# Attention ahead of two expert stages: probabilities turned in 32x32 blocks, v weighed in 32x64 tiles, rounds placed under the w1/w2 products

### What is the reference?

```python
# attention: B, H, S, D = 8, 8, 576, 64; keys and values are averaged over 8 neighbours -> 72 keys
k_p = k.reshape(B, H, 72, 8, D).mean(axis=3)
v_p = v.reshape(B, H, 72, 8, D).mean(axis=3)
scores = (1 / np.sqrt(D)) * np.matmul(q, k_p.transpose(0, 1, 3, 2))
attn = np.exp(scores - np.max(scores, axis=-1, keepdims=True))
attn = attn / (np.sum(attn, axis=-1, keepdims=True) + 1e-09)
x = np.matmul(attn, v_p).transpose(0, 2, 1, 3).reshape(4608, 512)
# stage 1
x = ((x @ w1) * (x @ w2) @ w3) @ w_out        # w1, w2 512x1024; w3 1024x1024; w_out 1024x512
# stage 2: each token goes to the expert with the largest gate logit, 8 experts
out[mask] = gate_w[mask, None] * (np.maximum(x[mask] @ w1[e], 0.0) @ w2[e])
```

### What was edited?

- `turn_p` and `copy_pts` are gone. VectorE turns the normalised probabilities by `dve.transpose` in 32x32 blocks into `ptt`. For this the 576 tokens of a batch are laid out as 4 groups of 144, and a round takes 32 tokens of each group; the fifth round takes the last 32 of each group again in part, so that all five rounds have 128 rows.
- `weigh_v` works once per batch in two parts rather than once per round: 48 products each, with 32 rows of keys, 64 columns and 144 tokens. v is laid out in three 32-row blocks per head, zeros where a block holds keys of another head; its pooled form goes through DRAM (`v_rows`) to be spread over the four row groups (`vp4`).
- `score` uses plain pooled keys (`kp`) with 64 rows per head: eight products with 72 keys each rather than four with 144 columns.
- The rounds of batch b+1 are run two in the `slots` of batch b-1 and three in the `products` of batch b; their softmax is cut in three parts, each placed behind one step. `weigh_v` is in `slots`.
- `gf` is gone: `ac` is multiplied in place. The x2 products use two banks rather than three, since the scores now have two of their own.

```diff
             def score(b, m):
-                T = tok(m)
                 if m == 0:
                     pe.wait_ge(q_in, 16 * (b + 1))
-                    pe.wait_ge(bd_ready, 4 * (b + 1))
+                    pe.wait_ge(kp_ready, 2 * (b + 1))
+                if m or not (isinstance(b, int) and b == 0):
+                    pe.wait_ge(sub_done, AT * b + m)
+                for n in range(PAIRS):
+                    for a in range(2):
+                        rows = slice(D * a, D * (a + 1))
+                        mm = pe.matmul(sct[:, a, KEYS * n:KEYS * (n + 1)], qt[rows, n, P * m:P * (m + 1)],
+                                       kp[rows, n, :], start=True, stop=True)
+                mm.then_inc(scored, 1)
...
-                for n in range(4):
-                    mm = pe.matmul(ab0[0:T, n // 2, (n % 2) * 2 * KEYS:(n % 2 + 1) * 2 * KEYS],
-                                   qt[:, n, P * m:P * m + T], bd[:, 2 * KEYS * n:2 * KEYS * (n + 1)], start=True, stop=True)
-                mm.then_inc(scored, 1)
-
-            def turn_p(b, m):
...
-                for h in range(H):
-                    mm = pe.transpose(ab1[0:KEYS, h // 4, (h % 4) * P:(h % 4 + 1) * P],
-                                      pb[:, h * KEYS:(h + 1) * KEYS], ident[:, :])
-                mm.then_inc(p_turned, 1)
-
-            def weigh_v(b, m):
...
-                for h in range(H):
-                    r = 64 * (h % 2)
-                    mm = pe.matmul(xtp[r:r + 64, h // 2, 0:T], vp[:, h * D:(h + 1) * D], pts[:, h, 0:T],
-                                   start=True, stop=True)
+            def weigh_v(b, part):
+                if part == 0:
+                    pe.wait_ge(p_turned, AT * (b + 1))
+                    pe.wait_ge(vp4_in, 64 * (b + 1))
...
+                        pe.wait_ge(g_ready, J * b)
                 else:
...
+                    pe.wait_ge(xh_ready, 8 * b + 4)
+                    pe.wait_ge(xl_ready, 8 * b + 4)
+                for n in range(2):
+                    for s in range(HB):
+                        for g in range(4):
+                            for a in range(2):
+                                h = 4 * a + 2 * part + n
+                                rows = slice(Q * g, Q * (g + 1))
+                                mm = pe.matmul(pv_bank(g)[D * a:D * (a + 1), n, :], vp4[rows, HB * h + s, :],
+                                               ptt[rows, first_block(h) + s, :], start=(s == 0), stop=(s == HB - 1))
                 mm.then_inc(pv_done, 1)
...
+            def slots(i, par, pv, att):
+
+                b = batch(i, par)
+                for n in range(2 * tiles_of(par)):
+                    mul_x2(i, par, n // 2, n % 2)
+                    if pv and n in (0, 2):
+                        weigh_v(b + 1, n // 2)
+                    if att and n in (1, 4):
+                        score(b + 2, n // 4)
...
+            def products(i, par, before_it, rounds):
...
                 for j in range(J):
                     a_b(b, j)
-                    if j == 0:
-                        turn_p(b, AT - 1)
-                        weigh_v(b, AT - 1)
...
+                    if j in rounds:
+                        score(b + 1, rounds[j])
...
+            def soft_turn(b, m):
+                dve.tensor_tensor(p3, p3, rc[:, :].unsqueeze(2).to_broadcast([P, H, KEYS]),
+                                  ALU.mult).then_inc(prob_ready, 1)
...
+                at = ROUND_AT[m]
+                dve.transpose(ptt[:, :, at:at + Q], pb[:, :].rearrange("p (i k) -> p i k", k=Q)).then_inc(p_turned, 1)
```

More of the change, by code:

```diff
@@ L281, in build @@
         pool_done = sem("pool_done")
+        kp_ready = sem("kp_ready")
         vp_ready = sem("vp_ready")
-        bd_ready = sem("bd_ready")
+        v_out = [sem(f"v_out{n}") for n in range(3)]
+        vp4_in = sem("vp4_in")
+        ident_made = sem("ident_made")
         scored = sem("scored")
@@ L410, in load_w12, with start_bank, x2_bank, pv_bank @@
             engine.dma_start(w12_raw(c), (w1_v if c < KC else w2_v)[c % KC]).then_inc(w12_in[w12_slot(c)], 16)
-        def wide_bank(n):
-            return (x2p, tr, rt)[n % 3][:, 0:XH]
+        def start_bank(n):
+            return (x2p[:, 0:XH], ab1[:, 1, 0:XH], rt[:, 0:XH])[n % 3]
+        def x2_bank(n):
+            return (x2p, rt)[n % 2][:, 0:XH]
         wps = ab0[:, 0, 0:FC * E]
-        def xt_banks(t):
-            first = isinstance(t, int) and t == 0
-            return (xtp, ab1[:, 0, :].rearrange("p (n t) -> p n t", n=KC) if first else tr3)
+        xt_banks = [sct[:, half, :].rearrange("p (n t) -> p n t", n=KC) for half in range(2)]
+        def pv_bank(g):
+            return (ab0, ab1)[g // 2][:, g % 2, 0:2 * QT].rearrange("p (n t) -> p n t", n=2)
+        def group_cols(g):
+            return slice(QT * g, QT * (g + 1))
         block = ctx.enter_context(nc.Block())
@@ L428, in load_q, with load_k @@
                 sp.dma_start(qt[:, :, :], q[b]).then_inc(q_in, 16)
[L430 to L441, removed]
-                else:
-                    sp.dma_start(kv[0:KEYS, slot, 0:2 * POOL * D], v[b, :, m, :]).then_inc(kv_in[slot], 16)
+            def load_k(b, m):
+                if not (isinstance(b, int) and b == 0):
+                    sp.wait_ge(v_out[2 - m], 16 * b)
+                sp.dma_start(kv[:, m, :].rearrange("p (n w) -> p n w", n=2),
+                             k[b, :, 2 * m:2 * m + 2, :]).then_inc(kv_in[m], 16)
@@ new lines, in spread_v, with bring_v @@
+            def spread_v(b):
+                for m in range(3):
+                    sp.wait_ge(v_out[m], 16 * (b + 1))
+                if not (isinstance(b, int) and b == 0):
+                    sp.wait_ge(pv_done, 2 * b)
+                for g in range(4):
+                    sp.dma_start(vp4[Q * g:Q * (g + 1), :, :].rearrange("r (a c) d -> r a (c d)", a=4),
+                                 v_rows[b].rearrange("(a r) x -> r a x", a=4)).then_inc(vp4_in, 16)
+            def bring_v(b, between=None):
+                load_v(b, 0)
+                load_v(b, 1)
+                if between:
+                    between()
+                store_v(b, 0)
+                load_v(b, 2)
+                store_v(b, 1)
+                store_v(b, 2)
+                spread_v(b)
@@ L445, in _, with bring_qk @@
+            def bring_qk(b):
+                sp.wait_ge(scored, AT * b)
+                load_q(b)
+                for m in range(2):
+                    load_k(b, m)
             for f in range(FC):
@@ L464, in _, with late_w12 @@
             sp.dma_start(x_rows[PAD_ROW:PAD_ROW + 1, DM:DM + 2], meta[0:1, 0, :]).then_inc(pad_stored, 16)
[L465 to L469, removed]
+            def late_w12():
+                for c in range(W12_DVE, W12_DVE + 2):
+                    load_w12(sp, c)
+            bring_v(0, late_w12)
+            for c in range(W12_DVE + 2, 2 * KC):
+                sp.wait_ge(w12l_late, c - W12_DVE - 1)
                 load_w12(sp, c)
+            bring_qk(1)
+            bring_v(1)
             def store_meta(i, par):
@@ L490, in pair @@
                     b, t0, G = batch(i, par), tau0(i, par), tiles_of(par)
[L491 to L496, removed]
                     if not (first and par == 0):
                         store_meta(i - 1 if par == 0 else i, 1 - par)
-                    if not att:
+                    if not last:
+                        bring_qk(b + 2)
+                    if last and par == 1:
                         sp.wait_ge(first_ready, 1)
@@ L510, in pair @@
                             x_stored[u % 2], 16)
+                    if not last:
+                        bring_v(b + 2)
             pair(0, True, False)
@@ L539, in _ @@
             pool.affine_select(out=before[:, :], in_=ones[:, :], compare_op=ALU.is_gt, fill=0.0,
                                base=0, pattern=[[1, P]], channel_multiplier=-1).then_inc(const_p, 1)
[L541 to L571, removed]
@@ new lines, in _, with pool_k @@
+            steps = Tally(1)
+            def pool_k(b, m):
+                pool.wait_ge(kv_in[m], 16 * (IN_SLOT[m] * b + 1))
+                t = kv[:, m, :].rearrange("p (n s k) -> p n s k", n=2, k=KEYS)
+                for w in (4, 2):
+                    pool.tensor_tensor(t[:, :, 0:w, :], t[:, :, 0:w, :], t[:, :, w:2 * w, :],
+                                       ALU.add).then_inc(pool_done, 1)
+                    pool.wait_ge(pool_done, steps.next())
+                if m == 0 and not (isinstance(b, int) and b == 0):
+                    pool.wait_ge(scored, AT * b)
+                pool.tensor_tensor(kp[:, 2 * m:2 * m + 2, :], t[:, :, 0, :], t[:, :, 1, :],
+                                   ALU.add).then_inc(kp_ready, 1)
@@ new lines, in pool_v @@
+            def pool_v(b, m):
+                pool.wait_ge(kv_in[m % 2], 16 * (IN_SLOT[m % 2] * b + 2 + m // 2))
+                t = kv[:, m % 2, 0:2 * POOL * D].rearrange("p (c s d) -> p c s d", c=2, s=POOL)
```

(253 more changed lines are left out.)

225 lines of the change are left out of this document (102 added, 123 removed).

### What did one profiled run look like?

How to read it: one execution, slowest core, us unless ns; L and a number is a source line. 1 busy time by engine, 2 the same in 40 slices (tenths; PEclk the granted TensorE clock), 3 DMA queues, 4 the chain that set the end, 5 groups by cost and what they waited for, 6 DMA issues and landing times.

```text
span 1299.4 us, 24469 instructions
## 1 busy us (share of the span) xinstructions
PE 1253.0 (96%) x9476; PEld 1197.3 (92%) x9477; DVE 536.3 (41%) x1275; ACT 324.6 (25%) x663; POOL 234.5 (18%) x284
## 2 busy tenths in 40 slices
PE   7899999999999989999999999999999999999995
PEld 7899989999989989989999989989898999989995
DVE  2673345446355436355445444362222224222221
ACT  2452232332232322232322332311111122111110
POOL 2435013004022013022013000021121211212111
PEclk9999999999999989999999999999999999999998
DMA  5731021031020021020031000424111110111111
GB/s 199 245 129 39 9 98 38 17 98 38 18 108 20 26 100 29 17 103 25 24 101 28 25 10 1 179 69 169 41 57 32 56 41 26 57 38 58 34 47 35
DMA packets 32972, 80.56 MB, mean 62 GB/s; under 512 B 8691, under 2 KB 8691, under 8 KB 31860
## 3 DMA queue, kind: packets, MB, share of 16 engines
q1 hardware_dynamic: 24036, 54.62, 12.4%
q0 software_dynamic: 6400, 20.50, 5.0%
q10 hardware_dynamic: 2448, 4.21, 1.0%
HBM read 60.40 MB, written 19.44 MB: 61 GB/s over the span
## 4 chain that ended last, share of the span: by engine, by line
PE 90%; DVE 4%; DMA 2%; issue 1%; ACT 1%; POOL 1%; SPq 0%; ACTq 0%; POOLq 0%; DVEq 0%
PE ab L676 16%; PE ab L677 15%; PE ab L678 15%; PE x2p L676 5%; PE x2p L678 5%; PE x2p L677 5%; PE rt L676 5%; PE rt L678 4%; PE rt L677 4%; PE ab L729 3%; PE ab L739 3%; PE xtp L753 2%; PE tr L676 2%; PE tr L678 2%; PE tr L677 2%
## 5 line engine op out<-in xcount | busy, mean ns | idle before, releaser
L676 PE MATMUL ab<-xth,e1h 128*128 128x256 f32 x608 | 170.2, 280 | 2.1 <-DVE xtl L1377 2.1
L677 PE MATMUL ab<-xtl,e1h 128*128 128x256 f32 x608 | 171.1, 281 | 0.0
L678 PE MATMUL ab<-xth,e1l 128*128 128x256 f32 x608 | 169.7, 279 | 0.0
L676 PE MATMUL ab<-xh,w1h 128*128 128x288 f32 x512 | 154.2, 301 | 7.9 <-issue 3.2
L677 PE MATMUL ab<-xl,w1h 128*128 128x288 f32 x512 | 151.5, 296 | 0.0
L678 PE MATMUL ab<-xh,w1l 128*128 128x288 f32 x512 | 151.4, 296 | 0.0
L676 PE MATMUL ab<-xh,w2h 128*128 128x288 f32 x512 | 151.4, 296 | 0.0
L677 PE MATMUL ab<-xl,w2h 128*128 128x288 f32 x512 | 151.4, 296 | 0.0
L678 PE MATMUL ab<-xh,w2l 128*128 128x288 f32 x512 | 151.3, 295 | 0.0
L1224 DVE TENSOR_TENSOR gf<-ab,ac 128x288 f32<-128x288 f32 x128 | 58.6, 458 | 215.6 <-ACT ac L1013 212.1
L1013 ACT ACTIVATE ac<-ab 128x288 f32<-128x288 f32 x128 | 52.7, 412 | 328.5 <-PE ab L678 328.5
(11 more groups left out here) (221 smaller groups left out, 2872.5 us busy)
## 6 DMA issues: line engine op xcount, KB each, us to landing
kv<-in_k SPq DMA_DIRECT2D x16, 576.0 KB
qt<-in_q SPq DMA_DIRECT2D x8, 1152.0 KB, 5.8
kv<-in_v SPq DMA_DIRECT2D x32, 288.0 KB
x_rows<-xr SPq DMA_DIRECT2D x36, 256.0 KB, 3.0
stage<-in_moe_w SPq DMA_DIRECT2D x8, 1024.0 KB, 11.8
w_raw<-in_moe_w ACTq DMA_DIRECT2D x16, 256.0 KB, 4.5
wo_raw<-in_moe_w_out SPq DMA_DIRECT2D x8, 256.0 KB, 7.5
wo_t<-in_w_out_t SPq DMA_DIRECT2D x8, 256.0 KB, 7.7
```

The source lines that it names most:

```text
L676: pe.matmul(outp, lh, rh, start=first, stop=False)
L677: pe.matmul(outp, lh, rl, start=False, stop=False)
L678: return pe.matmul(outp, ll, rh, start=False, stop=last)
```

### How fast was the old version?

| | before |
|---|---|
| median of 3 runs | 1299.17 us (1297.33 to 1300.15) |
| the profiled execution | 1301.27 us, its span 1299.4 us |
| PE (matmul) | 1253.0 us busy, 96% of the span |
| PEld (weight load) | 1197.3 us, 92% |
| DVE (VectorE) | 536.3 us, 41% |
| ACT (ScalarE) | 324.6 us, 25% |
| POOL (GpSimd) | 234.5 us, 18% |
| chain that ended last, by engine | PE 90%, DVE 4%, DMA 2% |
| mean granted TensorE clock | 0.992 |

### Faster or slower?

New time over old: 0.9641, so faster.

| | before | after |
|---|---|---|
| median | 1298.78 us (1297.33 to 1300.15, 4 runs) | 1252.3 us (1250.02 to 1254.1, 4 runs) |
| ratio to before | | 0.9641, 95% interval 0.9622 to 0.9661 |
| span of the profiled execution | 1299.4 us | 1252.3 us |
| PE busy | 1253.0 us (96%) | 1213.1 us (97%) |
| DVE / ACT / POOL busy | 536.3 / 324.6 / 234.5 us | 549.8 / 284.3 / 207.5 us |

The kernel is 46.5 us faster by the medians, 47.1 us by the two spans. By stages of the profiled executions: 51.6 us come from the batches, the opening gives 4.6 us back, the expert stage is untouched.

A forecast was written before the change was run, and what follows sets the result against it. TensorE, busy 96% of the span, was taken as the bound. Attention falling from 16.3 to 11.3 us a batch saves 40 us in eight, smaller waits some 6 us: 1253 us predicted, range 1236 to 1276.

The forecast's parts named there:

- PE time as paid in full: Attention work on TensorE, busy 96% of the span, costs its full time: about 15.5 us a batch before the change.
- The transposes leave PE: In the attention rounds, transposes (0.87 us a round before) and their copy go off TensorE; VectorE takes the transposes.
- Scores at 1.15 us a round: Scores after: sixteen records of 72 columns in two row tiles, 0.9 us plus 0.25 for changes, 5.8 us a batch.
- V products at 20 to 31 ns a record and 5.5 us a batch: V products after: 192 records in eight tiles side by side, loading and issue setting the pace, 0.5 us for changes included.
- the named way to a slower kernel: Scores and v products: row tiles don't work side by side, about 22 us a batch, 1344 us; slower had chance 0.08.
- Waits: TensorE waits saved: 0.8 us a batch for turned probabilities' copy, some 6 us at the batch boundary and in the opening.
- The sum: Attention in eight batches: 11.3 us against 16.3 a batch, 40 us saved, plus some 6 us from smaller waits.
- VectorE has room: In a w1/w2 step VectorE idles 2.37 us, room for one softmax part, so it takes the transposes with few stalls.

### Why was the prediction right?

The time came as forecast, 1252.3 us against 1253 us in a range of 1236 to 1276 us. The main cause of the outcome is TensorE time taken away: in the batches' stretch PE was busy 41.4 us less (733.5 to 692.1 us) on a span that PE fills to 96%. It also idled 10.2 us less there.

- The forecast took PE time as paid in full. Right: with every transpose of the kernel before issued twice the kernel took 37 us more, 35 us being their own time; with every v product twice it took 24 us more, of the 32 us that they cost. Had the gain come from moved rounds and filled gaps, with the attention's products in time that PE would have idled, both would have added less than 15 us.
- The transposes leave PE. Right, and the largest term: 0.87 us a round, 31 us over the 36 rounds of that stretch, where PE's busy time fell by 41 us in all.
- Scores at 1.15 us a round. Nearly: 1.24 us. The records stream half as many columns as those before but are twice as many, 55 ns apart, and that only while the two row tiles, each with a PSUM bank of its own, alternate: four products in a row in one tile took the round from 1.11 to 1.62 us and the kernel to 1271.0 us.
- V products at 20 to 31 ns a record and 5.5 us a batch. Mis-sized on the safe side: 15.8 ns, 3.8 us a batch. The upper end was the pace of two column tiles before (31 ns from start to start), the lower one an estimate without a row of its own, and eight tiles went below both. Whether row tiles work side by side was the named way to a slower kernel, and the order of the loops decides it: with the same products ordered so that only the column tiles alternate, a record took 47.8 ns at full clock, and the kernel 1327.1 us, slower than before the change. The forecast had 60 ns for that case, and 0.11 us for each score record, which it took from the transposes as a weight load of 128 columns; the transposes load 72 columns, and score records in one row tile at a time took 90 ns. Whether the order acts through the row tiles themselves or through the PSUM banks that go with them, no run separates.
- Waits: 0.8 us a batch for the copy of turned probabilities, and some 6 us more at the batch boundary and in the opening. This step was wrong for the opening. In the batches 10.2 us of idle time went. The opening grew by 4.6 us, though it holds 2.3 us less attention (four rounds of 3.07 us before; five score rounds and the v products, 10.0 us, after). Its PE idle time rose from 15.0 to 18.7 us and its granted clock fell from 1.00 to 0.95, a cost that the forecast didn't have. With q of batch 0 loaded before the early weights the opening was 95.0 us, nearly the 94.3 us of before, and the kernel took 1248.5 us.
- The sum. The forecast was 34 us of PE time (15.5 to 11.3 us a batch) and 12 us of waits, 46 us together. Over the two spans PE was busy 39.9 us less and idled 7.2 us less, 47.1 us. PE time was worth more than estimated, by the v products (3.8 us a batch for 5.5); the scores (6.2 us for 5.8) and the rounds before (3.07 us each for 3.2) took a part of that back. The waits were worth less, by the opening. That the total came within 1 us is luck: the two misses cancel.
- VectorE has room. Right: it got 40 turns of 778 ns, and only batch 1's first v products waited for it, 2.2 us once, with the clock at 0.81 and 0.76 in the two stretches of 4 us from 160 us.

The Trainium skill, "TensorEngine Tiling (Array Packing)", section "Key Properties", states that different tiles can load weights and multiply in parallel. The traces agree: 15.8 ns a record with eight tiles in turn, 47.8 ns with two.

The section "Instruction Overhead" of the same page of the Trainium skill, "TensorEngine Tiling (Array Packing)", puts about 60 cycles on each matmul, an estimated 25 ns at 2.4 GHz. The measured pace is 15.8 ns a record, below it, but an f32 product stands as two records, 31.6 ns, above it. So the pace of a product doesn't contradict the figure, and whether it holds for each record no run here shows.

### What carries over to other kernels?

Where TensorE fills the span, price every transpose on it from start to start, and see whether a 32x32 turn on an engine with slack, with the contraction cut to 32 rows, serves as well. Packed tiles brought their full gain here only when consecutive instructions named different row tiles, with a PSUM bank for each: put the loop over tiles innermost, and price the rounds at both paces first. When work is moved earlier in an opening, check that its input is loaded by then, since a gap on TensorE can be followed by some microseconds at a lower clock (here 0.81 and 0.77 in the two stretches of 4 us from 44 us, around the end of a wait of 2.9 us for q).

### What did the runs show of the hardware?

- The granted clock fell to half without any idle time of PE. With the v products ordered by token group, behind 5.7 us of v products in one row tile at a time it was 0.86, 0.50 and 0.79 in three stretches of 4 us with PE busy in all of each. The same products with the tiles in turn (1.78 us) left it at 1.0 in batch 1's slots. Over the kernel with the token groups outermost the clock was 0.971 rather than 0.990, and about 26 of the 75 us by which it was slower are left for the clock once the longer v products (49 us) are taken off.
- Gaps of PE don't always bring the clock down. In the opening before, PE was busy 2.38 us of the 4 us from 44 us and all of the 4 us ahead of them, and the clock stayed at 1.00. After, it was busy 2.24 us of the 4 us from 40 us and 2.83 us of those from 44 us, and the clock was 0.81 in the stretch from 44 us and 0.77 in the next.
- A 32-row, 64-column f32 record of 144 columns follows the last one after 15.8 ns, with eight tiles in turn, though it lasts 281 ns itself: the length of a record says nothing of the cost of packed products.
